# Numbering the first expert's rows on chip, fewer loads ahead of the first pass, and a last block ordered by bank

**Trace summary.** One profiled execution on the slowest core, in us unless ns is written; L12 is line 12 of the kernel. 1 busy time (PEld: TensorE's weight loads), 2 busy tenths in 40 slices (PEclk: granted clock), 3 DMA queues, 4 the chain that ended last, 5 costly groups with the idle time before them and its releaser, 6 DMA issues.

```text
span 542.0 us, 9236 instructions
## 1 busy us (share of the span) xinstructions
PE 509.1 (94%) x3340; PEld 444.6 (82%) x3340; DVE 306.2 (56%) x586; ACT 239.9 (44%) x431; POOL 101.3 (19%) x95
## 2 busy tenths in 40 slices
PE   4978887999999999999899999999999999999993
PEld 3857666999999999999778888888888888888882
DVE  2785866686877767867563534454343535444320
ACT  1323522665675665666643434353333435343220
POOL 3314332140430412403381000021000003000002
PEclk9997987999999999999999999999999999999997
DMA  8999941947638557476385232234322235200002
GB/s 299 306 213 350 274 174 36 341 136 281 205 134 299 190 185 261 162 259 231 113 143 91 79 119 114 77 117 128 145 77 77 79 119 192 78 1 0 1 0 77
DMA packets 20796, 83.51 MB, mean 154 GB/s; under 512 B 6334, under 2 KB 6590, under 8 KB 13600
## 3 DMA queue, kind: packets, MB, share of 16 engines
q1 hardware_dynamic: 16560, 76.04, 43.0%
q0 software_dynamic: 3248, 6.69, 3.3%
q10 hardware_dynamic: 960, 0.39, 0.3%
HBM read 78.00 MB, written 6.35 MB: 156 GB/s over the span
## 4 chain that ended last, share of the span: by engine, by line
PE 88%; DVE 4%; DMA 3%; issue 3%; POOL 1%; POOLq 0%; ACT 0%; DVEq 0%
PE up_ps L960 14%; PE up_ps L962 14%; PE up_ps L961 14%; PE acc_ps L967 10%; PE acc_ps L961 8%; PE acc_ps L960 8%; PE acc_ps L962 8%; PE acc_ps L968 5%; DMA tile_in<-qkv 2%; PE sc_ps L824 2%; PE y_ps L861 1%; PE tp_ps L954 1%; DMA ct<-consts 1%; PE y_ps L838 1%; PE st_ps L853 1%
## 5 line engine op out<-in xcount | busy, mean ns | idle before, releaser
L671 DVE TENSOR_TENSOR w_lo<-stage,w_hi 128x1024 fp32r<-128x1024 f32 x112 | 142.9, 1282 | 0.1
L504 ACT CAST w_hi<-stage 128x1024 fp32r<-128x1024 f32 x112 | 115.8, 1041 | 0.0
L803 DVE TENSOR_TENSOR act_out<-up_ps,act_out 128x512 f32<-128x512 f32 x48 | 33.2, 692 | 143.5 <-ACT act_out L576 143.5
L576 ACT ACTIVATE act_out<-up_ps 128x512 f32<-128x512 f32 x48 | 28.7, 598 | 159.7 <-PE up_ps L962 159.7
L967 PE MATMUL acc_ps<-h_two,w_hi 128*128 128x432 f32 x256 | 82.5, 374 | 0.0
L960 PE MATMUL up_ps<-mid_hi,w_lo 128*128 128x512 f32 x192 | 75.8, 395 | 2.3 <-issue 1.9
L962 PE MATMUL up_ps<-mid_hi,w_hi 128*128 128x512 f32 x192 | 75.7, 394 | 0.0
L961 PE MATMUL up_ps<-mid_lo,w_hi 128*128 128x512 f32 x192 | 75.7, 394 | 0.0
L961 PE MATMUL acc_ps<-w_lo,h_two 128*128 128x512 f32 x192 | 75.3, 392 | 0.0
L960 PE MATMUL acc_ps<-w_hi,h_two 128*128 128x512 f32 x192 | 74.9, 390 | 0.0
L960 PE MATMUL up_ps<-x_two,w_lo 128*128 128x216 f32 x256 | 72.0, 281 | 2.9 <-DVE x_two L748 2.9
(11 more groups left out here) (126 smaller groups left out, 706.7 us busy)
## 6 DMA issues: line engine op xcount, KB each, us to landing
stage<-experts SPq DMA_DIRECT2D x32, 1024.0 KB, 5.7
stage<-dense SPq DMA_DIRECT2D x24, 1024.0 KB, 4.8
tile_in<-qkv SPq DMA_DIRECT2D x24, 512.0 KB, 10.0
token_rows<-x_wt SPq DMA_DIRECT2D x12, 256.0 KB, 11.5
out_sb<-decay SPq DMA_DIRECT2D x4, 256.0 KB, 7.9
act_out<-decay SPq DMA_DIRECT2D x2, 256.0 KB, 7.1
rows<-token_rows,pick POOLq DMA_INDIRECT x18, 5.8
ct<-consts ACTq DMA_DIRECT2D x1, 240.5 KB, 5.9
```

What stands on the lines that cost most here:

```text
L504: nc.scalar.copy(w_hi[:, ring, :, :], src).then_inc(hi_done, 1)
L576: nc.scalar.activation(act_out[:, g % 2, :], up_ps[:, g % 2, :], ACT.Sigmoid).then_inc(sig_done, 1)
L671: nc.vector.tensor_tensor(w_lo[:, ring, :, :], src, w_hi[:, ring, :, :].bitcast(F32), ALU.subtract).then_inc(lo_done, 1)
L803: nc.vector.tensor_tensor(act_out[:, g % 2, :], up_ps[:, g % 2, :], act_out[:, g % 2, :], ALU.mult).then_inc(silu_done, 1)
```

**Starting point.**

| | us |
|---|---|
| median of three runs (542.97 to 546.51) | 543.05 |
| the profiled execution, own time | 544.14 |
| its span | 542.0 |
| TensorE busy in the span | 509.1 (94%) |
| VectorE busy | 306.2 (56%) |
| ScalarE busy | 239.9 (44%) |
| GpSimd busy | 101.3 (19%) |
| the first product of the first pass begins at | 89.10 |
| the first product of the dense layer begins at | 266.05 |

**Computes.**

```python
def _attn_ref(q, k, v):                      # (2, 8, 768, 64) each
    B, H, S, D = q.shape
    gamma = 1.0 - 2.0 ** (-5.0 - np.arange(H, dtype=np.float32))
    scale = 1.0 / np.sqrt(D)
    state = np.zeros((B, H, D, D), dtype=np.float32)
    for t in range(S):
        state = gamma[None, :, None, None] * state + np.einsum('bhd,bhe->bhde', k[:, :, t], v[:, :, t])
        y[:, :, t] = scale * np.einsum('bhd,bhde->bhe', q[:, :, t], state)

def _moe_ref(x, w_gate, w1, w2, capacity):   # N, D, E, F = 1536, 512, 8, 1024; capacity 384
    logits = x @ w_gate
    expert_idx = np.argmax(logits, axis=1)
    ...
    for i in range(N):                       # a token gets the next row of its expert
        e = expert_idx[i]
        if counts[e] < capacity:
            disp[e, counts[e]] = x[i]
            pos[i] = counts[e]
            counts[e] += 1
            keep[i] = True
    h = np.maximum(np.einsum('ecd,edf->ecf', disp, w1), 0.0)
    y = np.einsum('ecf,efd->ecd', h, w2)
    for i in range(N):
        if keep[i]:
            out[i] = gate_w[i] * y[expert_idx[i], pos[i]]

def _moe2_ref(x, w_in, w_out):               # w_in (512, 2048), w_out (2048, 512)
    h = x @ w_in
    g = h * (1.0 / (1.0 + np.exp(-h)))
    return g @ w_out
```

**Patch.**

- The decay table is loaded for one chunk in place of six; GpSimd makes the other five by a factor for each head. Every tile but the first comes in one load of 1 MB in place of two of 512 KB, and the second tile's load is issued when the first half of the first has landed. The constants are loaded in two parts, and PE begins the first scores without waiting for them.
- Two units (1 MB each) of the first expert's weights are loaded among the tiles, and the other two behind the first gather; before, three were loaded among the tiles and one right after.
- The ids are no longer written tile by tile: GpSimd writes 0/1 marks of the first nine tiles (`mark_early`), and 18 small products (`find_picks`) turn them into the row numbers for the first gather. All 12 writes of ids come behind that gather.
- VectorE's splits of the first weights leave the last tiles and stand between the routing and the first pass. The first pass's transposed rows are handed on in halves. The table of passes is worked out on VectorE between the steps of the first pass, in four parts, which is written out apart from the loop.
- The first two steps of the dense layer stand inside the branch of the pass's width, and the dense steps wait for fewer passes. The last four steps of the last block run bank by bank.

```diff
+LAST = 4
+LATER = 3
...
-    time = np.arange(SEQ).reshape(CHUNKS, 1, 1, PART)
-    by_head = gamma.reshape(DC, 2).T[None, :, :, None] ** (time + 1.0) / np.sqrt(HD)
-    full = np.broadcast_to(by_head[:, :, None], (CHUNKS, 2, HD, DC, PART))
-    return full.reshape(CHUNKS, PART, DM).astype(np.float32)
+    by_head = gamma.reshape(DC, 2).T[:, :, None] ** (np.arange(PART) + 1.0) / np.sqrt(HD)
+    return np.repeat(by_head, HD, axis=0).reshape(PART, DM).astype(np.float32)
...
             def load_tile(t):
                 if t >= LOADS:
                     sp.wait_ge(y_done, t - LOADS + 1)
-                for i, done in ((0, qk_in), (1, kv_in)):
-                    sp.dma_start(tile_in[:, t % LOADS, 2 * i:2 * i + 2, :].rearrange("p s n -> p (s n)"),
-                                 qkv[t, :, 2 * DM * i:2 * DM * (i + 1)]).then_inc(done[t % LOADS], 16)
-                if t < CHUNKS:
-                    sp.dma_start(decay_of(t), decay[t, :, :]).then_inc(decay_in[t], 16)
+                if t == 0:
+                    sp.dma_start(tile_in[:, 0, 0:2, :].rearrange("p s n -> p (s n)"), qkv[0, :, 0:2 * DM]
+                                 ).then_inc(qk0_in, 16)
+                    sp.dma_start(tile_in[:, 0, 2:4, :].rearrange("p s n -> p (s n)"), qkv[0, :, 2 * DM:4 * DM]
+                                 ).then_inc(tile_done[0], 16)
+                else:
+                    sp.dma_start(tile_in[:, t % LOADS, :, :].rearrange("p s n -> p (s n)"), qkv[t, :, :]
+                                 ).then_inc(tile_done[t % LOADS], 16)
...
             for t in range(TILES):
+                if t == 1:
+                    sp.wait_ge(qk0_in, 16)
                 load_tile(t)
                 if t >= 6:
                     store_rows(t - 6)
-                if t in (5, 7, 9):
-                    u = (5, 7, 9).index(t)
-                    load_unit(u, experts[0, u, :, :])
-            for u in range(3, UNITS):
+                if t in (4, 6):
+                    load_unit(t // 2 - 2, experts[0, t // 2 - 2, :, :])
+            for t in range(TILES - 6, TILES):
+                store_rows(t)
+            sp.wait_ge(rows_in[1], 16)
+            for u in range(2, UNITS):
                 load_unit(u, experts[0, u, :, :])
-            for t in range(TILES - 6, LATE):
-                store_rows(t)
-            sp.wait_ge(filed, 16 * LATE)
-            load_picks(0)
-            for t in range(LATE, TILES):
-                store_rows(t)
             sp.wait_ge(filed, 16 * TILES)
             sp.wait_ge(table_done, 1)
...
+            def decay_table(c0):
+                if c0 == 1:
+                    pool.wait_ge(decay_in, 16)
+                step = ct[:, C_STEP + c0 * DC:C_STEP + (c0 + 1) * DC]
+                nc.gpsimd.tensor_tensor(decay_of(c0).rearrange("p (c n) -> p c n", c=DC),
+                                        decay_of(0).rearrange("p (c n) -> p c n", c=DC),
+                                        step.unsqueeze(2).to_broadcast([PART, DC, PART]), ALU.mult
+                                        ).then_inc(decay_done, 1)
...
+            def mark_early(t):
+                pool.wait_ge(routed, t + 1)
+                if t == 0:
+                    pool.wait_ge(columns_in, 16)
+                nc.gpsimd.tensor_scalar(early_marks[:, t, :], columns_sb[:], pos[:, t:t + 1], first[:, t:t + 1],
+                                        ALU.is_equal, ALU.mult).then_inc(early_marks_done, 1)
             for t in range(TILES):
                 decay_values(t)
...
                     pool.wait_ge(no_ids_set, 1)
                     pool.dma_start(expert_ids.rearrange("(p n) o -> p (n o)", p=PART), no_ids[:]
                                    ).then_inc(no_ids_out, 16)
+                if 1 <= t < CHUNKS:
+                    decay_table(t)
                 if t >= 3:
-                    file_tokens(t - 3)
+                    mark_early(t - 3)
             last_row = pool.to_reg(TOKENS - 1)
             last_early = pool.to_reg(PART * LATE - 1)
...
             pool.wait_ge(rows_cleared, 1)
             for i in range(4):
                 pool.wait_ge(rows_out[i], 16 * len(range(i, LATE, 4)))
-            pool.wait_ge(picks_in, 16)
-            gather_rows(token_rows[0:PART * LATE, :], last_early)
-            for t in range(LATE, TILES):
+            pool.wait_ge(pick0_done, 1)
+            gather_rows(token_rows[0:PART * LATE, :], pick0, last_early)
+            for t in range(TILES):
                 file_tokens(t)
             for i in range(4):
                 pool.wait_ge(rows_out[i], 16 * len(range(i, TILES, 4)))
-            pool.wait_ge(table_done, 1)
+            pool.wait_ge(class_done, 1)
             n_pass = pool.value_load(passes[0:1, 0:1], min_val=EXPERTS, max_val=PASSES - 1)
-            pool.sem_inc(mid_done, 2)
+            pool.sem_inc(mid_done, 2 + 2 * LATER)
             with pool.Fori(0, n_pass) as p:
-                pool.wait_ge(picks_in, 16 * p + 32)
-                pool.wait_ge(rowsT_done, p + 1)
+                pool.wait_ge(picks_in, 16 * p + 16)
+                pool.wait_ge(half_done, 2 * p + 2)
                 pool.sem_inc(gather_turn, 1)
-                gather_rows(token_rows, last_row)
+                gather_rows(token_rows, pick, last_row)
+                pool.wait_ge(table_done, 1)
...
-            act.dma_start(ct[:], consts).then_inc(consts_in, 16)
+            act.dma_start(ct[:, 0:C_BEFORE], consts[:, 0:C_BEFORE]).then_inc(masks_in, 16)
+            act.dma_start(ct[:, C_BEFORE:], consts[:, C_BEFORE:]).then_inc(consts_in, 16)
+            act.dma_start(decay_of(0), decay).then_inc(decay_in, 16)
...
-                if TILES - AHEAD <= t < TILES - 1:
-                    split_hi(t - TILES + AHEAD, 16)
...
+                if TILES - 1 - AHEAD <= t < TILES - 1:
+                    split_hi(t - TILES + 1 + AHEAD, 16)
             copy_lT(TILES - 1)
             weigh_rows(TILES - 2)
             softmax_sum(TILES - 1)
             weigh_rows(TILES - 1)
-            split_hi(AHEAD - 1, 16)
-            act.wait_ge(table_done, 1)
+            act.wait_ge(class_done, 1)
...
-                act.wait_ge(rowsT_done, p1 + 1)
+                act.wait_ge(half_done, 2 * p1 + i + 1)
...
+            def prepare():
+                dve.wait_ge(consts_in, 16)
+                nc.vector.tensor_copy(token_u[:], ct[:, C_TOKEN:C_TOKEN + TILES])
+                nc.vector.tensor_copy(before_b[:], ct[:, C_BEFORE:C_BEFORE + PART]).then_inc(setup_done, 1)
+                nc.vector.tensor_copy(pair_b[:].rearrange("p t n -> p (t n)"), ct[:, C_PAIR:C_PAIR + 2 * TILES]
+                                      ).then_inc(setup_done, 1)
+                dve.wait_ge(gate_in, 32)
+                nc.vector.tensor_copy(cap_f[:], cap_i[:]).then_inc(cap_done, 1)
...
+            def mark_rows(t):
+                if t == LATE:
+                    dve.wait_ge(columns_in, 16)
+                nc.vector.tensor_scalar(marks[:, t - LATE, :], columns_sb[:], pos[:, t:t + 1],
+                                        first[:, t:t + 1], ALU.is_equal, ALU.mult
+                                        ).then_inc(marks_done, 1)
+            def add_picks():
+                dve.wait_ge(picks_done, 1)
+                dve.wait_ge(logits_done, TILES - 1)
+                sums = pick_ps.rearrange("p (a n) -> p a n", n=2)
+                link(nc.vector.tensor_scalar(pick_sum[:], sums[:, :, 0], float(PART), float(ABSENT), ALU.mult, ALU.add))
+                nc.vector.tensor_tensor(pick0[:], sums[:, :, 1], pick_sum[:], ALU.add).then_inc(pick0_done, 1)
...
+                    prepare()
+                if 2 <= t < TILES - 1:
                     place_rows(t - 2)
-                if t >= TILES - LO_AHEAD:
-                    split_lo(t - TILES + LO_AHEAD, t - TILES + LO_AHEAD + 1)
+                if t == TILES - 1:
+                    add_picks()
                 if t >= 1:
                     choose_expert(t - 1)
+            place_rows(TILES - 3)
+            mark_rows(TILES - 3)
             scale_x(TILES - 1)
             read_ranks(TILES - 2)
             place_rows(TILES - 2)
+            mark_rows(TILES - 2)
             choose_expert(TILES - 1)
             read_ranks(TILES - 1)
             place_rows(TILES - 1)
+            mark_rows(TILES - 1)
...
+            def clear_tails(bank):
+                for s in range(2):
+                    last = nc.vector.memset(bank[:, :, WIDE * s + NARROW[0]:WIDE * (s + 1)], 0.0)
+                return last
+            clear_tails(up_ps)
             dve.wait_ge(x_wt_done, TILES)
-            for s in range(2):
-                nc.vector.memset(up_ps[:, :, WIDE * s + NARROW[0]:WIDE * (s + 1)], 0.0)
-                last = nc.vector.memset(acc_ps[:, :, WIDE * s + NARROW[0]:WIDE * (s + 1)], 0.0)
-            last.then_inc(acc_read, 4)
+            clear_tails(acc_ps).then_inc(acc_read, 4)
+            split_lo(0, 1)
+            split_lo(1, 2)
             split_xT(0, 0)
```

(188 more changed lines are left out.)

74 lines of the change are left out of this document (34 added, 40 removed).

**Estimate beforehand.** TensorE was taken to bound the passes and dense layer, loads and routing the part before the first pass, where the change acts. 6 + 2.5 + 4 + 1 + 1 - 1.5 = 13 us gained, so 530 us, range 523 to 537.

**After the run.** The kernel now needs 1.5% more time.

The changed kernel took 552.08 us (median of four runs, 549.95 to 553.17) against 543.01 us of the kernel before in the same runs: a ratio of 1.0152, 95% interval 1.0112 to 1.0192. It is slower. The profiled execution took 553.17 us, its span is 551.4 us.

What follows compares the result with a forecast made beforehand.

Steps and rivals of the forecast that it cites:

- TensorE would get 6 of 7.5 us back among the tiles: Tiles, from 27 us: taking five decay tables, two weight units and nine id writes out gives back 6 of 7.5 us.
- 2.5 us at the start: Start of the kernel: 2.5 us gained, since the first scores no longer wait for all constants.
- 4 us between the last tile and the first pass: Last tile's scores to first pass, 21.5 us: pass table, two weight splits and a wait leave, two splits enter; 4 us gained.
- 1 us ahead of the dense layer: Ahead of the dense layer: the 1.88 us there is half hidden, 1 us gained.
- 1 us at the end: End: last scatter starts about 1 us after the last product, not 3.2; a stall costs 1 us back; 1 us gained.
- The first pass pays 1.5 us for the table and the later ids: First pass carries the table, second pass's ids come later: 1.5 us charged for the second pass's transposes.
- It would end slower only if the writes held up the second pass's rows by over 13 us: Second pass's transposes: twelve id writes behind the gather delay its rows over 13 us; time then 546 us; slower: chance 0.02.

**Why the prediction was wrong.**

The forecast was 530 us, faster by 13; the kernel got slower, 552.1 us against 543.0.

**The main cause.** Twelve writes of 128 ids of 4 bytes each, sent back to back behind the first gather, hold up two loads of weights (1 MB each) that the change issues at the same moment. The loads took 14.7 and 25.5 us to land where 5.0 is usual, a packet of 8 KB taking 2.4 us in place of 0.29; ScalarE stood 26.2 us before the split of weights, and TensorE 12.3 us for the hidden values behind it. With the writes left out the loads landed in 4.9 and 6.9 us, and that wait fell to 1.8 us; so it did with the loads moved to among the tiles, and with the same writes sent to places 384 bytes apart (one execution).

**A second cause lay hidden behind it.** The second pass's ids are loaded only when the table of passes is done, and the change works that table out between the first pass's steps: the load went out at 14.5 us into the first pass without the writes, where before it went out 5.0 us into it. It needs 13.4 us up to the gathered rows, and TensorE, unhindered, transposes these at 17.4 us into the pass. In the changed kernel itself the table was done at 96.6 us and the last write of ids had landed at 101.2, so the writes hid the table. The four runs that cross the two causes, as ratios to the kernel before, measured alongside each:

| | ids written | ids left out |
|---|---|---|
| table inside the first pass | 1.0152 (1.0112 to 1.0192) | 1.0056 (1.0026 to 1.0087) |
| table ahead of it | 1.0223 (1.0187 to 1.0259) | 0.9897 (0.9859 to 0.9935) |

Taking the table out alone wins nothing, since the ids still land too late; taking the writes out alone wins 0.9% (1.0056 over 1.0152), since the table then holds the rows; both together win 2.5%. Neither cause can be priced by itself. With both taken out the time was 534.2 us against 539.9 of the kernel before: 5.7 us won, still not the 13 of the forecast.

Step by step:

- *TensorE would get 6 of 7.5 us back among the tiles, since some 3 MB of loads and writes leave the stretch from 27 us.* The size came near, but by luck, as the reason was in the main another. The twelfth tile's scores begin 7.4 us earlier (60.2 against 67.6); with the nine writes of ids put back among the tiles, and all else as in the change, they begin at 65.2. So some 5 of the 7.4 us came from taking out these writes, which are 4.6 KB in all. Nor were 3 MB there to take: from 27 to 42 us the kernel before moved 3.20 MB in all, and its last decay table had been asked for at 22.5 us.
- *2.5 us at the start.* Wrong, it was nothing. The first scores begin 1.7 us earlier (5.5 against 7.2), but the second tile's load is now issued only when the first half tile has landed, and lands 7.3 us later: the second tile's scores begin at 12.8 us, against 12.6 before.
- *4 us between the last tile and the first pass.* Near: 18.0 us in place of 21.5.
- *1 us ahead of the dense layer and 1 us at the end.* The first was 1.9, the whole wait. At the end the last scatter starts 1.0 us after the last product in place of 3.2, but from the dense layer's first product to its last it takes 1.6 us longer, where 1 was charged; with the landing, 0.6 won.
- *The first pass pays 1.5 us for the table and the later ids.* This is the step that failed: up to the transposes in the second pass, 23.2 us were paid, of which 18.4 are TensorE's waits (12.3 for hidden values, 6.1 for rows) and the other 4.8 fall where the granted clock was 0.84 and 0.68 in the mean; no run priced the clock by itself.
- *It would end slower only if the writes held up the second pass's rows by over 13 us.* The right suspect, but only one of its victims: the rows cost 6.1 us, and the weight loads beside the writes twice that. What the writes do to other transfers was not in the sum at all.

The profile of before had a sign of it, though not a clean one. From 27 to 42 us its DMA engines were 0.99 busy at 213 GB/s; in the stretch after, they moved 353 GB/s at a share no lower:
```profile
42.00:55.30 13.30, 13.05 (x174) 11.08 (x174) 7.68 (x34) 5.80 (x17) 5.27 (x6) 0.80 1.04 353
```
The prediction read a share of 0.99 as engines with too much to move, and counted the bytes taken away. But engines that are busy and slow carry packets that take long, and then the question is what holds them. The slowest part, 91 GB/s from 36 to 41 us, lies inside the 10.5 us that one write of ids took to land (issued at 30.4). Yet three more were issued in the stretch with 353 GB/s, so this profile alone does not name the cause. The run with the nine writes put back into the changed kernel's tiles does: a tile's load took 13.6 us there, where the longest without them took 9.5.

The Trainium skill, in DMA: Bandwidth & Descriptors, section "Issuing engines are not separate DMA queues", says that transfers issued by GpSimd and by SyncE run on the same 16 engines and interleave. The traces agree: with the writes spread apart, 136 packets of GpSimd's queue and 276 of SyncE's went through in the same six us. With the writes close together it was 2 and 28, so both were held.

What stays open: which part of the way to memory is held when writes fall close together (no run looked below the packet), and where the rest of the forecast 13 us went beyond the two causes and the 2.5 us at the start.

**What to carry to other kernels.**

Small scattered writes aren't priced by their bytes: before moving a bunch of them, look what loads will be in flight beside them, and read a high DMA share with few GB/s as packets that take long, and look for what holds them. Work that is taken off a critical path into a later stage must be followed to its next reader: here the table's was the load of ids for the pass after. Where two late inputs feed the same engine, undoing one shows little; cross them before pricing either.

**What the runs showed of the hardware.**

- Twelve writes of 128 times 4 bytes that land next to each other, by expert, held up two loads of another queue: 2.4 us for an 8 KB packet. The same writes with their places 384 bytes apart left it at 0.29 us (one execution). The Trainium skill, in DMA: Bandwidth & Descriptors, section "Specifications", says that a transfer under 512 bytes is done as a read, a change and a write. No run here shows whether that happens; both kinds of writes are under that size, and only the close ones were dear, so the size alone doesn't decide.
- The close writes and the loads hold each other: with the two loads beside them, the last write landed 18.1 us after its issue. With all weights loaded early, and so no weights in flight beside the writes, it landed after 8.2 us (issued at 84.2, landed at 92.4).
